# One 64-row tile for the keys that two heads leave over, heads copied out of PSUM sooner, and a reordered prologue

## What was changed

- The tile of slot MID. Before, `p_hi` and `p_lo` of it were 128 rows each (first head's 64 rows, then the second's), and each head multiplied all 128 rows by its values with zeros in the other head's rows, in three parts like any tile. Now one tile of 128 rows holds, for one head, the high part in 64 rows and the low part in the other 64, and the values repeat that head's 64 rows in both halves: two parts (`v_hi`, `v_lo`) do what three did. For this ScalarE makes two copies of 64 rows in place of one of 128, and GpSimd two subtractions of 64 rows in place of one of 128. The host lays out the repeated values.
- The copy of a head from PSUM stands right after `exps` of slot 2 and slot 7, ahead of that slot's `high_probs`; before it stood ahead of `exps` of slots 3 and 8. The products with the values are cut into slots a little differently.
- The first chunk's normalization starts in the last five slots of the pair before the last, one piece a slot, and its split, its weights and the first `up` products come sooner.
- The prologue: TensorE multiplies 18 times zeros by zeros into `o_ps` before the first scores; the first slot computes `scores_t` before the next pair's `scores`; the queue stores and loads the first maxima ahead of some of the deals.

```diff
@@ low_probs (GpSimd)
+                p, hi = prob[:, s % RAW, :], p_hi[:, r, :]
+                if s != MID:
+                    pool.tensor_tensor(p_lo[:, r, :], p, hi.bitcast(F32), ALU.subtract).then_inc(p_lo_done, 1)
+                else:
+                    a, b, other = slice(0, REST), slice(REST, P), p_lo[:, r, :]
+                    at_least(pool, p_lo_done, done - 2)
+                    pool.wait_ge(max_split, PAIR * (2 * i + e) + (3 if exists(*pair_at(i, e + 1)) else 2))
+                    pool.tensor_tensor(hi[b, :], p[a, :], hi[a, :].bitcast(F32), ALU.subtract).then_inc(p_lo_done, 1)
+                    pool.wait_ge(p_lo_done, done - 1)
+                    pool.tensor_tensor(other[a, :], p[b, :], other[b, :].bitcast(F32), ALU.subtract).then_inc(p_lo_done, 1)
+                    pool.wait_ge(p_lo_done, done)
@@ high_probs (ScalarE)
-                act.activation(p_hi[:, r, :], prob[:, s % RAW, :], ACT.Copy).then_inc(p_hi_done, 1)
+                p = prob[:, s % RAW, :]
+                if s != MID:
+                    act.activation(p_hi[:, r, :], p, ACT.Copy).then_inc(p_hi_done, 1)
+                else:
+                    for part, n in ((p_hi, 0), (p_lo, REST)):
+                        own = slice(n, n + REST)
+                        act.activation(part[own, r, :], p[own, :], ACT.Copy).then_inc(p_hi_done, 1)
@@ step (ScalarE)
-                    if s == 3 and not (isinstance(i, int) and 2 * i + e == 0):
-                        pi, pe = pair_at(i, e - 1)
-                        copy_head(pi, 2 * pe + 1)
...
-                    if s == SLOTS - 1:
+                    exps(i, e, s)
+                    if s == 2 and not (isinstance(i, int) and 2 * i + e == 0):
+                        pi, pe = pair_at(i, e - 1)
+                        copy_head(pi, 2 * pe + 1)
+                    if s == SLOTS - 2:
                         copy_head(i, 2 * e)
-                    exps(i, e, s)
@@ values (TensorE)
+                    v, p = v_lo if part == 1 else v_hi, p_lo if part == 2 else p_hi
+                    last = 1 if s == MID else 2
+                    if s == MID:
+                        p = p_lo if side else p_hi
+                        pe.wait_ge(p_lo_done, parts_to(i, e, s) - 1 + side)
...
-            prev = [((1, 0), (1, 1), (1, 2), (2, 0)), ((2, 1), (2, 2), (3, 0), (3, 1)),
-                    ((3, 2), (4, 0), (4, 1), (4, 2))]
+            prev = [((1, 1), (1, 2), (2, 0), (2, 1)), ((2, 2), (3, 0), (3, 1), (3, 2)), ((4, 0), (4, 1), (4, 2))]
             first = {3: ((0, 0), (0, 1), (0, 2), (1, 0)), 4: ((1, 1),), 5: ((1, 2), (2, 0), (2, 1), (2, 2)),
-                     6: ((3, 0), (3, 1), (3, 2)), 7: ((4, 0), (4, 1), (4, 2))}
-            second = {8: ((0, 0), (0, 1), (0, 2))}
+                     6: ((3, 0), (3, 1), (3, 2)), 7: ((4, 0), (4, 1))}
+            second = {8: ((0, 0), (0, 1), (1, 0))}
@@ step and prologue (TensorE)
+                    if (isinstance(i, int) and 2 * i + e + s == 0):
+                        pe.wait_ge(max_done, SLOTS)
+                        scores_t(i, e, s)
+                        scores(ei, ee, es)
+                        continue
...
-                    if final and s >= 5:
-                        if s == 5:
+                    if final and s >= 4:
+                        if s == 4:
                             pe.wait_ge(max_done, SLOTS * PAIRS)
-                        up(0, 0, True, range(s - 5, s - 4))
+                        up(0, 0, True, ((0,), (1, 2), (3,), (4,), (5,))[s - 4])
+            pe.wait_ge(warm_set, 1)
+            for _ in range(WARM):                     # WARM = 18
+                pe.matmul(o_ps[:, 0, 0:HALF], p_lo[:, 0, 0:P], p_lo[:, 0, 0:HALF], start=True, stop=True)
@@ prologue (queue of SyncE)
             load_v(0, 0)
+            store_max(0, 0)
             deal_high(0, 2, qk_hi_done)
-            store_max(0, 0)
-            deal_low(0, 2)
             sp.wait_ge(s_done, NT)
             load_max(0, 0)
+            deal_low(0, 2)
             load_v(0, 1)
@@ step (VectorE)
-                    if isinstance(i, int) and (2 * i + e, s) == (PAIRS - 2, SLOTS - 1):
-                        for r in range(ROLL):
-                            dve.wait_ge(head_moved[r], 16 * (heads // ROLL - 1))
-                        normalize(0, inverse_first)
+                    if isinstance(i, int) and 2 * i + e == PAIRS - 2 and s >= SLOTS - NK:
+                        if s == SLOTS - NK:
+                            for r in range(2):
+                                dve.wait_ge(head_moved[r], 16 * (heads // ROLL - 1))
+                        normalize(0, inverse_first, (s - (SLOTS - NK),))
```

More of the change, by code:

```diff
@@ L63, in build_program @@
     FIRST_OPS = 5
+    WARM = 18
     LOW = 16
@@ L181, in build_program @@
         first_ops = sem("first_ops")
+        warm_set = sem("warm_set")
         qk_in = [sem("qk_in0"), sem("qk_in1")]
@@ L283, in early_tile, with parts_to @@
             return (*pair_at(i, e + 1), s)
-        def used_up(i, e, s, back):
+        def parts_to(i, e, s, back=0):
             s -= back
@@ L406, in step @@
                 head(load_max, i, e, 1)
+                if isinstance(i, int) and 2 * i + e == PAIRS - 2:
+                    for r in range(2):
+                        sp.wait_ge(inverse_out[r], 16 * (LAST_PAIR_OF_CHUNK_0 // 2 + (1 if r == 0 else 0)))
+                    load_inverse(0, inverse_first)
                 head(load_qk, i, e + 3, 0)
@@ L417, in step @@
                 head(load_max, i, e + 1, 0)
+                if isinstance(i, int) and 2 * i + e == PAIRS - 2:
+                    load_w(0)
                 pair(store_inverse, i, e - 1)
@@ L458, in _ @@
             step(last - 1, 1)
-            for r in range(2):
-                sp.wait_ge(inverse_out[r], 16 * (LAST_PAIR_OF_CHUNK_0 // 2 + (1 if r == 0 else 0)))
-            load_inverse(0, inverse_first)
             step(last, 0)
-            load_w(0)
             step(last, 1)
@@ L500, in _ @@
         def _(pool):
-            ones, side = slice(D, D + 1), slice(REST, P)
+            ones = slice(D, D + 1)
             jobs = [(qx[D:P, 0, :], 0.0), (qx[D:P, 1:ROLL, :], 0.0), (zeros[:, :], 0.0),
@@ L513, in _ @@
             pool.memset(guard[D:D + 1, :], 1e-9).then_inc(consts_set, 1)
-            pool.memset(v_hi[REST:P, 0, MID, ones].bitcast(F32), 0.0).then_inc(consts_set, 1)
-            pool.memset(v_hi[0:REST, 1, 0, ones].bitcast(F32), 0.0).then_inc(consts_set, 1)
-            pool.wait_ge(consts_set, CONSTS + 3)
+            pool.wait_ge(consts_set, CONSTS + 1)
             def split_v(i, j):
@@ L524, in low_probs @@
             def low_probs(i, e, s):
-                n = number(i, e, s)
                 r = (SLOTS * e + s) % RP
[L527 to L530, removed]
+                done = parts_to(i, e, s)
+                pool.wait_ge(p_hi_done, done)
+                at_least(pool, pv_done, parts_to(i, e, s, RP))
+                p, hi = prob[:, s % RAW, :], p_hi[:, r, :]
[9 more added lines that the diff above has]
+                    pool.wait_ge(p_lo_done, done)
             def low_max(i, j):
@@ L598, in exps @@
                 act.wait_ge(st_done, n + 1)
-                at_least(act, p_lo_done, n + 1 - RAW)
+                at_least(act, p_lo_done, parts_to(i, e, s, RAW))
                 act.activation(halves(prob[:, s % RAW, :]), ps[:, :, 0:HALF], ACT.Exp,
@@ L605, in high_probs @@
                 act.wait_ge(mask_done, n + 1)
-                at_least(act, pv_done, used_up(i, e, s, RP))
-                act.activation(p_hi[:, r, :], prob[:, s % RAW, :], ACT.Copy).then_inc(p_hi_done, 1)
+                at_least(act, pv_done, parts_to(i, e, s, RP))
+                p = prob[:, s % RAW, :]
[5 more added lines that the diff above has]
+                        act.activation(part[own, r, :], p[own, :], ACT.Copy).then_inc(p_hi_done, 1)
             def copy_head(i, j):
@@ L634, in high_x, with early @@
                     act.activation(x_hi[:, k, :], xT[:, k, bass.ds(c * CH, CH)], ACT.Copy).then_inc(x_hi_done, 1)
[L636 to L642, removed]
+            def early(pair, s):
+                if pair == PAIRS - 2 and s == SLOTS - NK + 1:
+                    for r in (2, 3):
+                        act.wait_ge(ops_in[r], dealt(last, r))
+                k = SLOTS * (pair - PAIRS + 2) + s - (SLOTS - NK + 1)
+                if 0 <= k < NK:
+                    high_x(0, (k,))
+                elif NK <= k < NK + 2:
+                    high_w(0, (k - NK,))
             def step(i, e):
@@ L669, in step @@
                         high_qk(mi, 2 * me + 1)
-                    if isinstance(i, int) and 2 * i + e == PAIRS - 1:
-                        early(s)
+                    if isinstance(i, int):
+                        early(2 * i + e, s)
             high_qk(0, 0)
@@ L680, in _ @@
             high_qk(0, 2)
-            act.wait_ge(consts_set, CONSTS + 3)
+            act.wait_ge(consts_set, CONSTS + 1)
```

(42 more changed lines are left out.)

## The computation

```python
def _attn_ref(q, k, v, tau):                  # q, k, v: (4, 8, 576, 64); tau = 0.02
    scale = 1.0 / np.sqrt(q.shape[-1])
    scores = scale * np.matmul(q, k.transpose(0, 1, 3, 2))
    thresh = np.max(scores, axis=-1, keepdims=True) - tau
    scores = np.where(scores >= thresh, scores, -1000000000.0)
    scores = scores - np.max(scores, axis=-1, keepdims=True)
    attn = np.exp(scores)
    attn = attn / (np.sum(attn, axis=-1, keepdims=True) + 1e-09)
    return np.matmul(attn, v).astype(np.float32)
...
x = attn_out.transpose(0, 2, 1, 3).reshape(2304, 512)
x = (x @ w_a) * (x @ w_b) @ w_out             # d_ff = 1536
h = x @ w_in                                  # 2304 x 1024
solu = h * softmax(h)
out = layer_norm(solu) * g_ln @ w_out2        # 2304 x 512
```

## The kernel as it stood

| | us |
|---|---|
| median of three runs (lowest, highest) | 1016.99 (1016.47, 1020.85) |
| profiled execution: its own time | 1015.74 |
| profiled execution: span | 1013.6 |
| TensorE busy in the span | 975.0 (96%) |
| VectorE, ScalarE, GpSimd busy | 536.9, 415.4, 256.3 |
| TensorE's share of the chain that ended last | 91% |

### One profiled run, no edit

One profiled execution on the slowest core, in us unless ns is written; L12 is line 12 of the kernel. 1 busy time (PEld: TensorE's weight loads), 2 busy tenths in 40 slices (PEclk: granted clock), 3 DMA queues, 4 the chain that ended last, 5 costly groups with the idle time before them and its releaser, 6 DMA issues.

```text
span 1013.6 us, 16645 instructions
## 1 busy us (share of the span) xinstructions
PE 975.0 (96%) x5844; PEld 924.3 (91%) x5844; DVE 536.9 (53%) x863; ACT 415.4 (41%) x739; POOL 256.3 (25%) x242
## 2 busy tenths in 40 slices
PE   5999999999998999999999999999999999999997
PEld 4999999999997999999999999999999878888886
DVE  7787878777877654321321321221223676655664
ACT  3677767777776644211211211211212422223321
POOL 3777777777777400000000000000000000000000
PEclk9999999999999999999999999999999999999999
DMA  7566666666663343210010010000020200000000
GB/s 184 148 157 156 147 152 156 161 148 150 150 151 85 108 144 108 62 32 1 1 31 0 0 31 0 0 0 0 0 83 1 82 21 21 21 21 23 28 21 31
DMA packets 51566, 71.31 MB, mean 70 GB/s; under 512 B 14552, under 2 KB 24920, under 8 KB 51536
## 3 DMA queue, kind: packets, MB, share of 16 engines
q1 hardware_dynamic: 51536, 70.94, 27.0%
HBM read 33.25 MB, written 5.32 MB: 38 GB/s over the span
## 4 chain that ended last, share of the span: by engine, by line
PE 91%; issue 4%; DMA 1%; SPq 1%; DVE 1%; ACT 1%; POOL 0%; POOLq 0%; DVEq 0%; ACTq 0%
PE PS L1104 12%; PE PS L1121 10%; PE PS L1123 10%; PE PS L1122 10%; PE PS L1067 8%; PE PS L1069 8%; PE PS L1191 5%; PE PS L1189 5%; PE PS L1190 5%; PE PS L1248 3%; PE PS L1250 3%; PE PS L1249 3%; PE PS L1224 3%; PE PS L1222 3%; PE PS L1223 3%
## 5 line engine op out<-in xcount | busy, mean ns | idle before, releaser
L529 POOL TENSOR_TENSOR p_lo<-prob,p_hi 128x576 fp32r<-128x576 f32 x144 | 210.1, 1460 | 80.4 <-ACT p_hi L607 79.2
L1067 PE MATMUL PS<-ops 128*128 128x288 f32 x642 | 179.2, 301 | 15.9 <-DVE ops L902 6.8
L1121 PE MATMUL PS<-x_hi,w_ab_rolled 128*128 128x384 f32 x576 | 192.5, 334 | 1.6 <-issue 1.6
L1123 PE MATMUL PS<-x_hi,w_ab_rolled 128*128 128x384 f32 x576 | 192.4, 334 | 0.0
L1122 PE MATMUL PS<-x_lo,w_ab_rolled 128*128 128x384 f32 x576 | 192.4, 334 | 0.0
L1069 PE MATMUL PS<-ops 128*128 128x288 f32 x642 | 176.2, 296 | 0.0
L941 DVE TENSOR_TENSOR gate<-gate,PS 128x384 f32<-128x384 f32 x72 | 39.9, 554 | 253.5 <-ACT gate L707 253.5
L707 ACT ACTIVATE gate<-PS 128x384 f32<-128x384 f32 x72 | 35.4, 492 | 268.7 <-PE PS L1123 268.7
L1067 PEld LDWEIGHTS PS<-ops 128*128 128x128 f32 x642 | 121.4, 189 | 21.0 <-issue 8.1
L826 DVE TENSOR_REDUCE neg_max<-PS 128x1 f32<-128x576 f32 x144 | 107.6, 749 | 47.4 <-PE PS L1069 46.4
L1069 PEld LDWEIGHTS PS<-ops 128*128 128x128 f32 x642 | 121.6, 189 | 0.0
(11 more groups left out here) (91 smaller groups left out, 1530.5 us busy)
## 6 DMA issues: line engine op xcount, KB each, us to landing
qk_raw<-qkT_dram SPq DMA_DIRECT2D x32, 288.0 KB, 3.1
ops<-qk_hi SPq DMA_DIRECT2D x62, 144.0 KB
ops<-qk_hi SPq DMA_DIRECT2D x31, 288.0 KB
ops<-qk_lo SPq DMA_DIRECT2D x62, 144.0 KB
v_raw<-v_tiles_dram SPq DMA_DIRECT2D x32, 160.0 KB, 2.5
xT<-head_sb SPq DMA_DIRECT2D x32, 144.0 KB, 3.2
out_dram<-o_sb SPq DMA_DIRECT2D x18, 256.0 KB, 2.0
stage<-inverse_dram SPq DMA_DIRECT2D x20, 192.0 KB, 3.9
```

What stands on the lines that cost most here:

```text
L529: pool.tensor_tensor(p_lo[:, r, :], prob[:, s % RAW, :], p_hi[:, r, :].bitcast(F32), ALU.subtract).then_inc(p_lo_done, 1)
L1067: pe.matmul(ps[:, b, 0:HALF], weights[0][:, r, own], moving[0][:, r, cols], start=(n == 0), stop=False)
L1121: pe.matmul(bank, w[:, 0, :], x_hi[:, k, :], start=(k == 0), stop=False)
L1123: ins = pe.matmul(bank, w[:, 1, :], x_hi[:, k, :], start=False, stop=(k == NK - 1))
```

## Measured

Change in run time: +1.5%.

| | before | after |
|---|---|---|
| median of four runs, us (lowest, highest) | 1016.73 (1015.15, 1020.85) | 1033.08 (1032.00, 1033.17) |
| ratio, 95% interval | | 1.0152 [1.0121, 1.0183] |
| profiled execution: span, us | 1013.6 | 1030.2 |
| TensorE busy, us (instructions) | 975.0 (5844) | 982.8 (5798) |
| VectorE, ScalarE, GpSimd busy, us | 536.9, 415.4, 256.3 | 532.8, 424.4, 280.0 |

The change made the kernel 1.5% slower: 16 us, where 19 us less were forecast. TensorE has 64 products fewer and 18 more in the prologue. 13.6 of the 16 us are there; the first copy is 2.1 us later.

What follows compares the result with a forecast made beforehand. TensorE was taken to bound the attention part. Savings of 8.7 + 10 + 2.5 + 1.5 less 3.5 made 19.2 us, from 1017.0 to 997.8; predicted 998 us, 8 times in 10 between 989 and 1008.

Steps and rivals of the forecast that it cites:

- the price of the tile: Attention pairs: subtractions of 64 rows give GpSimd 1.4 us and ScalarE 0.7 us more a pair; 3.5 us taken off.
- strongest way to the other side: Middle of each pair: doubled GpSimd step delays products by 1.5 us a pair, 24 us, to 1022 us; slower 0.03.
- the saved products: Each head's last value product: two parts instead of three, 64 matmuls fewer on TensorE, saving 8.7 us.
- the sooner copy: Changes of heads: copying ahead of ScalarE's rounding ends some 0.6 us sooner, saving 10 of TensorE's 13.6 us of waits.
- The prologue: Kernel start: zero products bring the first 12 matmuls to 0.136 us each, maxima come sooner; 2.5 us saved in all.
- The sooner preparation of the first chunk: First chunk after attention: starting it sooner saves 1.5 us.

## Review

### Why the prediction was wrong

**The main cause.** GpSimd takes as long for 64 rows as for 128 (1.43 and 1.44 against 1.436 us), so the new tile puts one more subtraction of 1.44 us into each pair, in a place where three later steps depend on GpSimd's order of work. With that one instruction cut to 2 of its 576 columns and all else kept, the kernel took 1010.0 us instead of 1033.1. With the whole tile and the cut of its products into slots as before, and all other parts of the change kept, it took 1008.2 us. With the tile alone in the old kernel, it took 1049.4 us, against 1018.0 for the old kernel beside it. TensorE's clock is not the cause: its mean granted clock was 0.991 to 0.994 in the kernel of 1008.2 us and 0.993 to 0.997 in that of 1033.1 us.

That 64 rows take as long as 128 agrees with the Trainium skill, "GPSIMD Engine Reference", section 2.1 (Instruction dispatch): each of the eight cores works on its own 16 partitions of every instruction, and the instruction is complete when all eight are. Half the rows leave half the cores without work and make nothing shorter, which is what the trace's 1.44 us show.

**How it reaches TensorE.** By three ways, of which the first two are of nearly equal length. First, the exponential of slot 7 waits for the buffer that slot 4's subtractions still read (1.02 us), and the copy of the first head waits behind it on ScalarE. Second, GpSimd splits the second head's values after these subtractions, and the second head's first product needs them. Third, SyncE's queue waits for that split (45.2 us in 15 waits) before it loads new values, and the load of the next pair's maxima stands behind it in the same queue. With nine buffers for the exponentials, the first way was gone and the time was no better (1034.8 us), since the second had ended 0.05 us from it. With the maxima's load moved ahead as well, the kernel took 1023.7 us. The 15 us that remain over the kernel with the old tile stand beside 14.9 us of TensorE's waits for the split of the values. That these are what remains is argued from the two numbers; moving that split was not tried.

**The step that failed: the price of the tile.** The forecast had the mechanism, the second subtraction of 1.4 us a pair and "GpSimd near 90%", but priced it by how full the engine would be and took off 3.5 us. Full it was not: from 60 to 200 us GpSimd was busy 109.3 of 140 us in the kernel after, 78%. It should have been priced by where the instruction stands. GpSimd, in the profile of before, was idle 80.4 us before its subtractions, and all of the added 23 us would have fitted in. It did not help, since that idle time lies elsewhere: in a pair of the kernel before, slot 4's subtraction ran from 212.45 to 213.89 us, the split of the values followed at 213.84 and slot 5's subtraction at 214.69, with no pause, and the next pauses (0.30 and 1.07 us) came behind those:

```profile
212.45 1.44 POOL L529 TENSOR_TENSOR p_lo<-prob,p_hi 128x576 fp32r<-128x576 f32 x1 [0.26 <-ACT p_hi L607]
213.84 0.80 POOL L521 TENSOR_TENSOR v_lo<-v_raw,v_hi 128x320 fp32r<-128x320 f32 x1
214.69 1.44 POOL L529 TENSOR_TENSOR p_lo<-prob,p_hi 128x576 fp32r<-128x576 f32 x1
```

The split and the free buffer, for which others wait, come directly after the added instruction and are late by its whole length, the end of the split by 0.4 us more, since it took 1.19 us there instead of 0.80. In the kernel after, GpSimd worked from 204.30 to 212.84 us with pauses of under 0.1 us. The "strongest way to the other side", 1.5 us a pair and 24 us in all, was the right one: cutting the second subtraction short gave back 23 us, 1.6 us a pair. It was given a chance of three in a hundred, though it named an instruction of known length with nothing to shorten it. Its time, 1022 us, was still 11 us short, mostly because it counted on the saved products (8.7 us) as the forecast did. In sum the tile was to bring 5.2 us (8.7 less 3.5) and cost 25, and all the rest was to bring 14 us (10 for the sooner copy, 2.5 for the prologue, 1.5 for the first chunk) and brought 10.

**The saved products, priced at 8.7 us.** They never showed. Even with the second subtraction cut short, the loop is 297.8 us with 64 products fewer, against 297.4 with the old tile. Less work for the engine that is 96% busy was worth nothing in this stretch, where it waits for the others. What took the saving up there (ScalarE's second copy, which GpSimd's first subtraction waits for, 15.0 us in 16 waits in the kernel after, is the nearest candidate) was not isolated.

**The sooner copy of the heads, priced at 10 of 13.6 us.** This fits what was measured, though the sooner copy was not tried alone. With the old tile and all the rest of the change, the sooner copy among it, TensorE's waits ahead of the value products fell from 13.6 us to 0.3 us, and the loop from 307.5 to 297.4 us. In the full change the gain lay under the larger loss: without the sooner copy the tile made the old kernel 31 us slower, and TensorE waited 30.2 us for the copies, against 14.5 us in the full change.

**The prologue, priced at 2.5 us.** Wrong in sign. The first real product started at 6.79 us, where it had started at 6.78, and the next ones followed 0.24 us apart as before: the 4.69 us of zero products ahead changed nothing, and without them the time was the same (1032.95 us). The first head was copied at 39.0 us instead of 36.9 (at 38.5 with the old tile), though its copy now stands a slot sooner. One candidate stands in SyncE's queue: the copies of the third head's operands were issued from 14.93 us on instead of 11.80, since the store of the first maxima, which went out at 14.18 us, now stands ahead of them. The share of this and that of the lower clock (below) were not separated. The sooner preparation of the first chunk, 1.5 us, was not measured by itself; with the old tile, everything but the tile is worth 10 us, all of it in the loop.

### What to carry to other kernels

Price added work on a "free" engine by its place in that engine's queue: follow what stands behind it and who waits for that, and give the whole length of the instruction to the path unless the engine shows idle time just there. Halving the rows of an instruction didn't halve its time on either engine here (1.44 us for 64 rows and for 128 on GpSimd, 0.68 us for both on ScalarE), so splitting a tile by rows into two instructions doubled the cost. When one wait is removed and the time stays, look at what the waiting engine names next: ways that end within a tenth of a microsecond of each other must be removed together. And look at what stands behind a waiting load in a DMA queue: moving one load ahead of it was worth some 8 to 11 us here.

### What the runs showed of the hardware that was not expected

At the start of the kernel after, the profile grants the full clock (1.00), and yet the products of 288 columns follow each other 0.24 us apart, the pace of 1.2 GHz:

```profile
1.23 4.69 PE L1186 MATMUL PS<-p_lo 128*128 128x288 f32 x18 [1.23 <-DVE p_lo L832]
6.79 0.58 PE L1091 MATMUL PS<-ops 128*128 128x288 f32 x1 [0.87 <-DVE ops L926]
7.17 0.44 PE L1093 MATMUL PS<-ops 128*128 128x288 f32 x1
...
10.95 0.37 PE L1091 MATMUL PS<-ops 128*128 128x288 f32 x1 [0.94 <-DVE neg_max L850]
11.16 0.29 PE L1093 MATMUL PS<-ops 128*128 128x288 f32 x1
```

Once the first of them is through (10.95 us), they are 0.13 us apart, the pace of 2.4 GHz, and in the kernel before from the same moment on (10.94). Where the column does show 0.50, from 13.83 to 16.23 us in the kernel after, the products are 0.24 us apart as well. So the pace of a product says more about the clock at the very start than the column does, and products of zeros from 1.23 us on did not bring the fast pace forward.

Then the clock fell to its lower level for a stretch in the kernel after; windows of 2 us show it:

```profile
12.00:14.00 2.00, 0.62 (x4) 0.42 (x4) 1.91 (x4) 0.21 (x1) 0.27 (x1) 0.95 0.89 244
14.00:16.00 2.00, 2.00 (x11) 2.00 (x10) 0.40 (x2) 0.68 (x1) 0.00 (x0) 0.50 0.09 21
16.00:18.00 2.00, 1.06 (x6) 0.74 (x6) 1.26 (x2) 0.00 (x0) 0.00 (x0) 0.69 0.96 215
```

0.50 is 1.2 GHz. TensorE had been idle for 1.38 us just before (until 13.62) and was busy 0.62 of the 2 us in which the fall began. All six kernels with the new order of the prologue had such a stretch in their first 30 us (with the old tile, for one, the mean clock was 0.61 from 12 to 20 us; without zero products 0.66 from 20 to 30 us), and neither of those with the old prologue had one there (before; with the new tile alone, both 1.00), though the latter had two later, at 82 and at 345 us. That is one trace for each kernel. It doesn't show that the new order of the prologue brings the stretch about: of the executions without a kept trace, those of the kernel before had a mean granted clock of down to 0.995 and those with the new tile alone of down to 0.990, so they had such stretches too, and no trace shows where. The order of the prologue was not tried by itself.
